# The residual of keys by state, a head a pass in the array's row halves

### What does this kernel compute?

```python
B, H, S, D = 4, 8, 768, 48                      # attention: a delta rule
for t in range(S):
    y[:, :, t] = einsum('bhd,bhde->bhe', q[:, :, t], state)
    v_old = einsum('bhde,bhd->bhe', state, k_n[:, :, t])
    state = state + beta * einsum('bhd,bhe->bhde', k_n[:, :, t], v[:, :, t] - v_old)
x = y as (B * S, H * D)
x = elu(x @ w_in) @ w_out                       # first MLP, 384 -> 2048 -> 384
h = x @ w_in2
return (h * sigmoid(1.702 * h)) @ w_out2        # second MLP
```

### Which lines change?

The stage is now numbered by four slots instead of by batch. A slot covers one parity of the heads of two batches (8 heads), in its own bank. Each head has a matmul of its own, with 64 of the array's rows and all 128 columns, and the state's 48 own columns as the moving operand; even heads use rows 0 to 63, odd heads rows 64 to 127, in turn. Two bursts of 16 matmuls are sent, one ahead of the last second products, one behind them. The matmul count of a round goes from 16 to 32, and nothing is woven into step 16.

```diff
-RESID_BEFORE = 2
+RESIDS = 4
...
-    at[FC - 1] = [("resid", b) for b in range(RESID_BEFORE + 1)]
-    at[FC] = [("resid", b) for b in range(RESID_BEFORE + 1, B)]
+    at[FC - 1] = [("resid", n) for n in range(RESIDS // 2)]
+    at[FC] = [("resid", n) for n in range(RESIDS // 2, RESIDS)]
...
-    for b in range(RESID_BEFORE):
+    for b in range(B // 2):
         at[VALUES + b].append(("values", b))
...
-    at[FC - 1] = (at[FC - 1][:RESID_BEFORE] + at[FC - 1][-2:-1] + [("values", RESID_BEFORE)]
-                  + at[FC - 1][RESID_BEFORE:-2] + at[FC - 1][-1:])
-    at[FC] = [x for b in range(RESID_BEFORE + 1, B) for x in (("values", b), ("resid", b))] + at[FC][B - RESID_BEFORE - 1:]
+    at[FC - 1] = at[FC - 1][:-1] + [("values", b) for b in range(B // 2, B)] + at[FC - 1][-1:]
...
                 if stage == "resid":
 
                     ps = filled(dve, "resid", i, it)
-                    dve.wait_ge(values_ready, it * B + i + 1)
-                    nc.vector.tensor_tensor(u_sb[:, heads, 0:D], v_sb[:, heads, :],
+                    dve.wait_ge(values_ready, it * B + (i // 2 + 1) * B // 2)
+                    own = bass.DynSlice(i // 2 * 2 * H + i % 2, H, step=2)
+                    nc.vector.tensor_tensor(u_sb[:, own, 0:D], v_sb[:, own, :],
                                             ps[:, 0:HD].rearrange("p (h e) -> p h e", e=D),
                                             ALU.subtract).then_inc(slot_read_dve, 1)
...
-                if stage == "resid":
-
-                    for a in range(PAIRS_B):
-                        p = PAIRS_B * i + a
-                        last = nc.tensor.matmul(ps[:, a * 2 * D:(a + 1) * 2 * D], kq_t[:, p, 0, :], state[:, p, :],
-                                                start=True, stop=True)
-                        if a == PAIRS_B - 1:
-                            last.then_inc(slot_filled, 1)
-                        yield
...
+            def residual(half, it):
+
+                banks = [take(pe, "resid", 2 * half + odd, it) for odd in range(2)]
+                for a in range(H):
+                    p = H * half + a
+                    for odd in range(2):
+                        rows = slice(HALF * odd, HALF * odd + HALF)
+                        last = nc.tensor.matmul(banks[odd][:, a * D:(a + 1) * D], kq_t[rows, p, 0, :],
+                                                state[rows, p, D * odd:D * odd + D], start=True, stop=True)
+                        if a == H - 1:
+                            last.then_inc(slot_filled, 1)
...
-                        for _ in stages_beside(before, it + 1):
-                            pass
+                        if left >= 1:
+                            residual(0, it + 1)
                         for _ in second_product(s - 1, it):
                             pass
                         for _ in second_product(s, it):
                             pass
-                        for _ in stages_beside(after, it + 1):
-                            pass
+                        if left >= 1:
+                            residual(1, it + 1)
                         for _ in first_product(FC, it):
                             pass
```

More of the change, by code:

```diff
@@ L223 @@
 PRODUCTS = {"sourc": 0, "clear": 0, "lanes": 0, "norms": 0, "value": 0, "place": 0, "colum": 0, "inver": 0, "gram": 0.5,
-            "resid": PAIRS_B}
+            "resid": 0}
 def products(stage, i):
@@ L246, in halves @@
     if s == FC - 1:
-        return stages[:RESID_BEFORE + 1], stages[-1:]
+        return stages[:RESIDS // 2 + 1], stages[-1:]
     counts = [products(*x) for x in stages]
@@ L918, in layers @@
                         if left >= 1:
-                            for stage, i in SCHEDULE[s][RESID_BEFORE + 1:-1]:
+                            for stage, i in SCHEDULE[s][RESIDS // 2 + 1:-1]:
                                 attention(stage, i, it + 1)
@@ L1001, in attention @@
                     return
+                if stage == "resid":
+                    return
                 if stage not in EMPTIED_BY:
@@ L1009, in attention @@
                     r, batches = i
-                    source = [("sweep", i)] if r else [("resid", b) for b in batches] * (it > 0)
+                    source = [("sweep", i)] if r else [("resid", n) for n in range(RESIDS)] * (it > 0)
                 elif stage == "sweep":
@@ L1163, in layers @@
                     if s + 1 == FC:
-                        before, after = ((SCHEDULE[s][:RESID_BEFORE], SCHEDULE[s][RESID_BEFORE:]) if left >= 1
-                                         else ([], []))
-                        for _ in stages_beside(before, it + 1):
-                            pass
+                        if left >= 1:
+                            residual(0, it + 1)
                         for _ in second_product(s - 1, it):
```

### What did one profiled run look like?

How to read it: one execution, slowest core, us unless ns; L and a number is a source line. 1 busy time by engine, 2 the same in 40 slices (tenths; PEclk the granted TensorE clock), 3 DMA queues, 4 the chain that set the end, 5 groups by cost and what they waited for, 6 DMA issues and landing times.

```text
span 1010.4 us, 23261 instructions
## 1 busy us (share of the span) xinstructions
PE 973.5 (96%) x9598; PEld 792.0 (78%) x9598; DVE 626.8 (62%) x1514; ACT 485.3 (48%) x760; POOL 60.0 (6%) x36
## 2 busy tenths in 40 slices
PE   4599998999999999999999999999999999999998
PEld 4477877787788887788878788878788878888887
DVE  6967799635687644677754578754568864433433
ACT  5346664743654533554443464363365353344432
POOL 4002200220100000020000020000020000000000
PEclk9699999999999999999999999999999999999999
DMA  9036767866675755665854777664766565576662
GB/s 318 32 89 231 261 227 252 278 232 210 209 192 168 215 158 157 216 204 143 253 152 123 249 211 193 199 173 128 243 192 192 167 172 143 146 224 194 191 198 65
DMA packets 71016, 191.93 MB, mean 190 GB/s; under 512 B 8192, under 2 KB 16384, under 8 KB 69376
## 3 DMA queue, kind: packets, MB, share of 16 engines
q1 hardware_dynamic: 70912, 190.44, 61.4%
HBM read 160.53 MB, written 29.88 MB: 188 GB/s over the span
## 4 chain that ended last, share of the span: by engine, by line
PE 89%; DVE 7%; ACT 2%; issue 2%; DMA 1%; ACTq 0%; DVEq 0%; SPq 0%
PE y_ps L1132 38%; PE h_ps L1113 37%; PE slot L1073 3%; PE slot L958 2%; PE slot L1042 2%; PE slot L1026 1%; PE y_ps L942 1%; DVE lanes L810 1%; PE slot L1052 1%; DVE inv_lane L816 1%; PE slot L961 1%; PE slot L1083 1%; ACT w_hl L643 1%; DVE w_hl L876 1%; DMA kq_t<-k_t 1%
## 5 line engine op out<-in xcount | busy, mean ns | idle before, releaser
L1132 PE MATMUL y_ps<-g_hi,w_hl 128*128 128x512 f32 x1152 | 363.9, 397 | 0.0
L1113 PE MATMUL h_ps<-x_hi,w_hl 128*128 128x512 f32 x1152 | 357.3, 394 | 5.6 <-DVE g_sb L892 3.1
L1113 PEld LDWEIGHTS h_ps<-x_hi,w_hl 128*128 128x128 f32 x1152 | 212.5, 188 | 51.4 <-issue 8.0
L1132 PEld LDWEIGHTS y_ps<-g_hi,w_hl 128*128 128x128 f32 x1152 | 210.6, 188 | 46.3 <-issue 1.3
L659 ACT CAST g_hi<-g_sb 128x512 fp32r<-128x512 f32 x192 | 119.2, 621 | 264.4 <-DVE g_sb L892 156.3
L1132 PE MATMUL y_ps<-g_lo,w_hl 128*128 128x512 f32 x576 | 224.6, 390 | 0.0
L1113 PE MATMUL h_ps<-x_lo,w_hl 128*128 128x512 f32 x576 | 221.2, 391 | 0.0
L901 DVE TENSOR_TENSOR g_lo<-g_sb,g_hi 128x512 fp32r<-128x512 f32 x192 | 132.8, 692 | 99.3 <-ACT g_hi L659 97.9
L1132 PEld LDWEIGHTS y_ps<-g_lo,w_hl 128*128 128x128 f32 x576 | 108.1, 188 | 23.5
L1113 PEld LDWEIGHTS h_ps<-x_lo,w_hl 128*128 128x128 f32 x576 | 108.2, 188 | 22.7
L892 DVE TENSOR_TENSOR g_sb<-h_ps,e_sb 128x512 f32<-128x512 f32 x96 | 66.0, 687 | 93.3 <-ACT e_sb L654 92.3
(11 more groups left out here) (127 smaller groups left out, 832.0 us busy)
## 6 DMA issues: line engine op xcount, KB each, us to landing
w_hl<-w_parts SPq DMA_DIRECT2D x320, 384.0 KB, 3.3
w_parts<-w_hl SPq DMA_DIRECT2D x32, 768.0 KB, 4.8
kq_t<-k_t SPq DMA_DIRECT2D x6, 1024.0 KB, 6.4
w_raw<-w_in SPq DMA_DIRECT2D x32, 192.0 KB, 2.5
w_raw<-w_out SPq DMA_DIRECT2D x32, 192.0 KB, 3.3
kq_t<-q_t SPq DMA_DIRECT2D x6, 1024.0 KB, 6.6
v_sb<-v_tok SPq DMA_DIRECT2D x6, 768.0 KB, 6.4
k_sb<-k_tok SPq DMA_DIRECT2D x6, 768.0 KB, 6.4
```

The lines of the kernel that those rows point to most:

```text
L1113: last = nc.tensor.matmul(h_ps[s % 2][:], w_hl[:, 0, ring, w, c * P:(c + 1) * P], x[:, m, c, :], start=(c, n) == order[0], stop=(c, n) == ...
L1132: last = nc.tensor.matmul(y_ps[c][:], w_hl[:, 1, ring, w, cols], g[:, g_buffer(s), :], start=f == 0 and n == 0, stop=f == FC - 1 and n == 2)
```

### What were the times without the change?

| | |
|---|---|
| time, median of 3 runs | 1012.36 us (1011.81 to 1013.32) |
| the profiled execution | 1012.18 us, span 1010.4 us |
| TensorE matmul busy | 973.5 us, 96% |
| VectorE, ScalarE, GpSimd busy | 62%, 48%, 6% |
| chain that ended last, by engine | PE 89%, VectorE 7%, ScalarE 2% |
| of it the residual's matmuls (line 1026) | 1% |
| granted TensorE clock, mean | 0.99 |
| residual's matmuls | 160 passes of 128x96, 21.9 us busy, 269 ns mean |

### What was expected?

TensorE was taken to bound the kernel; bursts of 1.93 us make 3.9 us a round against 3.4, so five rounds lose about 2.4 us. Forecast 1014.6 us, between 1007.5 and 1016.2 us.

### What happened to the run time?

The kernel needs nearly the same time, 0.15% more.

The changed kernel takes 1014.11 us (median of 20 runs, 1013.36 to 1015.08) against 1012.46 us for the kernel before on the same chip (20 runs, 1011.14 to 1013.32): a ratio of 1.0015 with a 95% interval of 1.0010 to 1.0021, 1.65 us slower.

What follows compares the result with a forecast made beforehand.

Steps and rivals of the forecast that it cites:

- the 106 ns of a whole-array pass of 96 columns: Residual before the change: 16 passes in 1.70 us, 106 ns each, read as the load of 128 fp32 weight columns.
- A burst was predicted at 1.93 us: Each new residual burst: 16 pairs, 1.75 us, plus about 0.2 us for the switch between whole array and tiles.
- The switch between whole array and tiles: On TensorE at each residual burst: about 0.2 us more, taken from the solve's 0.91 us for 0.69 us of rounds.
- the step on VectorE: At step 16: VectorE's work same in size, its results some 0.4 us before TensorE asks, so no new wait.
- its first step: Chain of waits 89% TensorE, never idle around the residuals; they cost the time their passes take from the products beside them.
- the case given the largest chance: Whole kernel slower by over 0.2%, chance 0.45; within 0.2% had 0.29, faster by over 0.2% had 0.26.
- The faster way that the prediction named: Movement 82 ns plus exposed load 24 ns, or halves hide each other's load: burst 0.9 to 1.3 us, kernel 1005 to 1008 us.

### Why was the prediction right in its sum, and what in it failed?

The main cause of the slower time is the weight load: the residual takes 0.54 us more in each full round, of some 0.84 us that a round loses. The prediction read the 106 ns of a whole-array pass of 96 columns as the load of 128 fp32 weight columns and said that the new passes would start in pairs at the same pace. That held: a pair starts every 111 ns; with half the columns moved it stays at 110 ns, and with half the weight columns it falls to 59 ns and the kernel to 1005.97 us. The Trainium skill, "TensorE: Matmul & The Clock Gate", section "LDWEIGHTS (loading the stationary operand)", states that the load takes the number of columns divided by 1.2, in ns, whatever the rows. Worked out from that, as an estimate, it is 107 ns for 128 and 53 ns for 64 columns; the traces agree but for some ns, with 111 and 59 ns.

A burst was predicted at 1.93 us and took 2.00 to 2.01, a round at 0.5 us more than before, and it was 0.54 us more (15.99 to 16.53 us in the stretch that holds it). With the old whole-array pairs at the new places this stretch took 15.92 us. The switch between whole array and tiles was put at 0.2 us, about as measured: 2.00 us less 16 pairs of 0.111.

What failed is the step on VectorE: "its results still come some 0.4 us before TensorE asks for them, so no new wait is expected". That looked only at step 16 of a block's 32, where the second MLP begins. There no wait came; but VectorE starts the second MLP 1.4 us later (639.48 us against 638.09 in one block), has almost no slack to make it up, and TensorE then waits in steps 20 and 21, 0.24 to 0.30 us a round. With the second burst moved behind the first product of the second MLP these waits were gone, and the kernel took 1011.97 us.

A smaller miss lies in its first step, that TensorE never idles around the residuals. In the first round a weight load behind the first burst waited 0.44 us for VectorE in the kernel before, and there the stretch grew by 0.26 us only.

The prediction also missed what went the other way. Without the two idle gaps named next, the five blocks with a residual are 4.1 us longer after, by the traces, and 1.65 us were measured. 2.0 us of the difference are the idle gaps of the kernel before, in the state stages of blocks 1 and 2, which the changed kernel does not have. They do not belong to the residual as such: with 49 useless matmuls in an idle time of the kernel before, one was gone and the other left 0.11 us, and the kernel was 1.8 us faster (0.9981, interval 0.9971 to 0.9990; 1.2 us of it are seen in the block that lost its gap). With 42 in the changed kernel one of 0.56 us came back. A further 0.6 us is the first block's earlier start in the trace of the changed kernel; starts differ by up to 1 us from trace to trace, so this is scatter. With it the 4.1 us come to 1.5, the difference of the two spans.

So the forecast of 1014.6 us came close to 1014.11 partly by luck, because two misses, some +1.3 us for the waits and -2.0 us for the gaps, nearly cancel. The sign does not rest on the weight load alone: without the waits the kernel took 1011.97 us, level with before (0.9996, 0.9987 to 1.0006). And the case given the largest chance, slower by over 0.2%, did not come; it was 0.15%. The faster way that the prediction named, a pair in 43 to 67 ns, is ruled out by the 111 ns.

### What carries over to other kernels?

For a short fp32 matmul compare the columns moved with the weight columns loaded. In the row halves two passes run beside each other, but each loads all its weight columns, so splitting a block-diagonal product gains nothing once the load sets the pace. Fewer weight columns gained here (1005.97 us, with half of the product left out), and so did more columns moved for each load (a burst of 1.70 us against 2.00). When work moves ahead of the start of a chain through other engines, follow the busiest of them to its next slack and not only to the next step. And a change of some tenths of a per cent in a kernel with dense runs of small matmuls should be compared by its steady blocks, as 49 useless matmuls in an idle time moved this one by 1.8 us.

### What did the runs show of the hardware that was not expected?

TensorE can idle at a place that hangs on its count of instructions, as if it had run out of them. Five times in three traces it idles for 0.47 to 1.41 us inside the state stage (64 passes, hence 128 instructions, 11 ns from pass to pass, right behind the dense output stages), with no semaphore shown, always when its count of instructions in the trace stands at 193 or 194 in a block of 256. In every trace that also holds for a gap of 0.20 to 1.06 us early in block 1. The instruction queue moves packets of 16 KB, and the idle time ended 1.2 to 1.6 us behind the end of its last packet. The five are: in the kernel before two, with the old pairs at the new places two, in the changed kernel with 42 matmuls more one; the changed kernel, its two variants with half a pass, that with the later burst, and before with 49 more have none in these five stages. That TensorE waits for the next packet of instructions is the likeliest reading; no run changes the transfers themselves.

The Trainium skill, "Runtime: NRT & Kernel Launch", section "Instruction fetch mechanics", states that each engine's instructions are refilled in blocks of 16 KiB, 256 instructions, and that this is mostly hidden behind issue. The size of the block agrees with the distance of the gaps' places; that it is hidden holds for most borders here but not for those. In the changed kernel with 42 matmuls more the same count also falls into the state stages of blocks 2 to 5, without a gap. In blocks 3 to 5 the last packet had ended 3.7 to 5.7 us earlier there, so the next instructions may long have been in place; in block 2 it was 1.5 us, as at the gaps, and the step was 0.18 us longer only. Why no gap came there is open.
